# Three reorderings in a fused attention, MLP and token-mixing kernel

### What is the reference?

```python
# attention: B=2, H=8, S=768, D=64; keep = global (8) or local (96 back) keys
scores = scale * q @ k.T + bias(distance, head); a = softmax(where(keep, scores, -1e9))
x = heads_merged(a @ v)                        # (2, 768, 512)
# mlp
xn = (x - mu) / sqrt(var + 1e-6) * g_ln
x = x + relu(xn @ w_ch1) @ w_ch2               # 512 -> 2048 -> 512
# rotation and mixing
theta = x @ w_theta
zr, zi = x * cos(theta), x * sin(theta)
y = einsum('ts,bsd->btd', w_tok_r, zr) + einsum('ts,bsd->btd', w_tok_i, zi)
u = x + y
out = u + relu(u @ w_ch)
```

### What was edited?

Six edits, by stage:

- Head tables: the limits are loaded by the SP queue, first. Of the first pair of heads, ScalarE instead of VectorE writes the half-width tables. `over` comes between the tables.
- Head order: the first masks of block 5 stand before `xnT_low`, the second behind it, the exps one step sooner; the norm's Newton steps stand four steps later; 5 and 2 dummy matmuls where there were 8 and 3.
- The first weights (`w1`, first quarter) are loaded in two halves, behind the loads of block 4, each with a semaphore of its own.
- Rotation: on TensorE tile t's transposes come before theta of tile t-1; on VectorE tile t's low part before theta's rounding.
- Mixing: all products but P2 take two inner tiles for each bank in turn (6 matmuls instead of 3), and ring slots are released by two.
- The add of P1, the second product, is spread over steps 3, 4 and 5 of the loop of apart sums.

```diff
-WARM = (8, 2, 2, 1, 3)
+WARM = (5, 2, 2, 1, 2)
-        SECOND_MASKS_AT[1], EXPS_AT[1], SECOND_EXPS_AT[2] = 5, 5, 5
+        EXPS_AT[0], SECOND_EXPS_AT[2] = 5, 5
+        def load_first(eng, half):
+            cs = slice(half * DC // 2, (half + 1) * DC // 2)
+            eng.dma_start(raw[:, 0, cs, :], w1[:, 0:FQ].rearrange("(c p) n -> p c n", p=P)[:, cs, :]).then_inc(
+                first_loaded[half], 16)
...
+            sp.dma_start(lim_i[:, :], limits).then_inc(const_loaded, 16)
             load_qk(0)
...
-            load_raw(sp, 0)
             load_qk(4)
+            for half in range(2):
+                load_first(sp, half)
...
-            dve.sem_inc(dist_ready, 1)
-            for h in range(2):
-                table(nc.vector, bias1, dist1[:, :], h, tables_ready)
-            for h in range(2):
-                table(nc.vector, bias0, dist0[:, 0:P], h, tables_ready)
+            table(nc.vector, bias1, dist1[:, :], 1, tables_ready)
...
-            for bias, dist in ((bias1, dist1[:, :]), (bias0, dist0[:, 0:P])):
-                for h in range(4, 6):
+            for bias, dist, hp in ((bias0, dist0[:, 0:P], 0), (bias1, dist1[:, :], 2), (bias0, dist0[:, 0:P], 2)):
+                for h in range(2 * hp, 2 * hp + 2):
...
+            masks(dve, 5, (0,))
             dve.wait_ge(gain_loaded, 16)
             for d in range(DC):
                 xnT_low(dve, 0, d)
-            masks(dve, 5, (0,))
+            masks(dve, 5, (1,))
...
-                if s == 3:
+                if s == 7:
                     norm_newton(dve, 0)
-                if s - 2 in STATS_AT:
-                    norm_newton(dve, STATS_AT[s - 2])
+                if s - 6 in STATS_AT:
+                    norm_newton(dve, STATS_AT[s - 6])
...
         def rotation_tensor(pe, t):
+            if t < TT:
+                pe.wait_ge(ch_added, CT * CHUNKS * LATE + t + 1)
+                ... transposes of tile t, moved up unchanged
             if 1 <= t < TT + 1:
                 m = t - 1
                 ... theta of tile m
...
+            PARTS_OF_P1 = {3: (0, 1), 4: (2,), 5: (3,)}
             for s in range(TILES + 1):
                 if s < TILES:
                     apart_sum(s)
+                if s in PARTS_OF_P1:
+                    add(P1, ds=PARTS_OF_P1[s])
                 if s >= 1:
                     apart_low(s - 1)
-            add(P1)
             add(P3)
...
-                for s in range(TILES):
-                    k = j * TILES + s
+                group = 1 if j == P2 else 2
+                for first in range(0, TILES, group):
+                    tiles = range(first, first + group)
                     if j == P2:
-                        rotation_tensor(pe, TILES + 1 + s)
+                        rotation_tensor(pe, TILES + 1 + first)
                     for d in range(DC):
...
+                        for s in tiles:
+                            k = j * TILES + s
+                            if d == 0:
+                                pe.wait_ge(part_loaded[k % RING], 16 * (k // RING + 1))
+                                pe.wait_ge(split, s + 1)
+                            for m, (zt, low_part) in enumerate(((high, 0), (high, 1), (low, 0))):
+                                last = nc.tensor.matmul(...)
+                        if first + group == TILES:
                             last.then_inc(y_mm, 1)
-                    if s < TILES - 1:
-                        last.then_inc(ring_used, 1)
+                    if first + group < TILES:
+                        last.then_inc(ring_used, group)
```

### What did one profiled run look like?

How to read it: one execution, slowest core, us unless ns; L and a number is a source line. 1 busy time by engine, 2 the same in 40 slices (tenths; PEclk the granted TensorE clock), 3 DMA queues, 4 the chain that set the end, 5 groups by cost and what they waited for, 6 DMA issues and landing times.

```text
span 520.4 us, 8774 instructions
## 1 busy us (share of the span) xinstructions
PE 511.6 (98%) x3326; PEld 466.5 (90%) x3326; DVE 282.9 (54%) x700; ACT 181.6 (35%) x455; POOL 260.7 (50%) x254
## 2 busy tenths in 40 slices
PE   8999999999999999999999999999999998999997
PEld 6788899889988998999889998888888998999997
DVE  7875757558557553322221322155555899995242
ACT  6654454354443521111101220265576323331010
POOL 5892733214404000799999889531345559920000
PEclk9999999999999999999999999999999999999999
DMA  8953044221320003047736625530022566637232
GB/s 242 306 205 89 1 159 159 63 79 41 93 69 0 23 0 122 8 155 274 272 123 240 249 96 213 212 122 1 1 60 64 147 185 164 194 99 216 64 117 91
DMA packets 27691, 65.27 MB, mean 125 GB/s; under 512 B 2816, under 2 KB 12032, under 8 KB 26112
## 3 DMA queue, kind: packets, MB, share of 16 engines
q1 hardware_dynamic: 27504, 64.70, 37.9%
q10 hardware_dynamic: 144, 0.00, 0.0%
HBM read 45.03 MB, written 19.66 MB: 124 GB/s over the span
## 4 chain that ended last, share of the span: by engine, by line
PE 86%; DVE 7%; ACT 3%; issue 2%; POOL 1%; DMA 0%; DVEq 0%; ACTq 0%
PE bank L1091 13%; PE bank L1071 13%; PE bank L1301 13%; PE bank L1319 12%; PE bank L1819 11%; PE bank L1854 6%; PE bank L1591 5%; PE bank L619 4%; PE bank L599 3%; PE bank L572 2%; PE bank L582 1%; DVE apart L1744 1%; DVE apart L1747 1%; PE bank L1001 1%; PE bank L538 1%
## 5 line engine op out<-in xcount | busy, mean ns | idle before, releaser
L1071 PE MATMUL bank<-xnT,w1h 128*128 128x256 f32 x384 | 73.3, 290 | 0.3 <-issue 0.3
L1301 PE MATMUL bank<-xnT,w1h 128*128 128x384 f32 x256 | 65.2, 335 | 0.0
L1071 PEld LDWEIGHTS bank<-xnT,w1h 128*128 128x128 f32 x384 | 59.7, 190 | 2.9 <-issue 1.2
L1071 PE MATMUL bank<-xnT,w1l 128*128 128x256 f32 x192 | 54.2, 282 | 0.0
L1819 PE MATMUL bank<-ring,z_hi 128*128 128x384 f32 x192 | 49.5, 338 | 0.1
L1282 ACT ACTIVATE hTh<-bank 128x384 fp32r<-128x384 f32 x32 | 15.5, 491 | 95.7 <-PE bank L1301 95.7
L522 ACT ACTIVATE sp_buf<-sp_buf,row_max 128x256 f32<-128x256 f32 (+1 forms) x96 | 46.0, 482 | 8.1 <-DVE row_max L463 8.1
L1301 PEld LDWEIGHTS bank<-xnT,w1h 128*128 128x128 f32 x256 | 46.4, 188 | 0.6
L1259 DVE SCALAR_TENSOR_TENSOR hTl<-bank,hTh 128x384 fp32r<-128x384 f32 x32 | 17.7, 557 | 50.7 <-ACT hTh L1282 50.7
L1301 PE MATMUL bank<-xnT,w1l 128*128 128x384 f32 x128 | 42.9, 335 | 0.0
L993 POOL TENSOR_TENSOR rstd<-rtmp,minus_half 128x2 f32<-128x2 f32 x6 | 4.4, 727 | 76.4 <-DVE rtmp L965 76.4
(11 more groups left out here) (173 smaller groups left out, 1285.1 us busy)
## 6 DMA issues: line engine op xcount, KB each, us to landing
ring<-tok_parts SPq DMA_DIRECT2D x42, 384.0 KB, 3.5
tok_parts<-tok_mixed SPq DMA_DIRECT2D x6, 1536.0 KB, 5.7
raw<-w SPq DMA_DIRECT2D x8, 1024.0 KB, 6.5
tok_parts<-tok_plain SPq DMA_DIRECT2D x6, 1152.0 KB, 5.2
tok_sb<-wtokT SPq DMA_DIRECT2D x6, 768.0 KB, 6.8
v_sb<-vwin SPq DMA_DIRECT2D x16, 256.0 KB, 2.9
k_sb<-kcols SPq DMA_DIRECT2D x16, 200.0 KB, 4.2
q_sb<-qT SPq DMA_DIRECT2D x24, 128.0 KB, 4.1
```

The source lines that it names most:

```text
L1071: last = nc.tensor.matmul(bank_of(n)[:, 0:AN], wt[q][:, d, f * P:(f + 1) * P], xnT[:, AT * c:AT * c + AT, low, d, :], start=(d, m) == orde ...
L1301: last = nc.tensor.matmul(h_bank[f % 2][:, 0:CN], wt[slot][:, d, fs], tokens(low, d), start=first, stop=(d == DC - 1 and wt is w1l))
```

### What were the times without the change?

| what | value |
|---|---|
| median of 3 runs | 523.39 us (521.75 to 523.79) |
| profiled execution | 522.16 us, span 520.4 us |
| PE (TensorE) busy | 511.6 us, 98% |
| DVE (VectorE) busy | 282.9 us, 54% |
| ACT (ScalarE) busy | 181.6 us, 35% |
| POOL (GpSimd) busy | 260.7 us, 50% |
| granted TensorE clock | 9 (tenths, 9 is 90% or more) in all 40 slices |
| chain that ended last | PE 86%, DVE 7%, ACT 3%, issue 2%, POOL 1% |

### What did the forecast say?

TensorE was taken to bound the kernel, busy 511.6 of 520.4 us. Gains of 0.4 + 1.3 + 0.1 (head), 0.3 (rotation) and 1.4 (mixing) make 3.5 us: 523.4 to 519.9 us, range 518.0 to 522.2.

### Faster or slower?

New time over old: 1.0078, so slower.

The changed kernel takes 526.57 us (median of 6 runs, 526.05 to 527.87), the kernel before 522.62 us in the same comparison. The ratio is 1.0078, 95% interval 1.0056 to 1.0100: it is slower by 4 us, where 3.5 us faster was forecast. (The forecast starts from 523.39 us, a median of three runs of the kernel before; with three more it is 522.62 us.) The profiled execution of the changed kernel took 527.4 us, its span is 525.6 us.

The account below looks back on a forecast made before the run.

Parts of the forecast that it names:

- the rotation was forecast as a gain of 0.3 us: Rotation: theta behind the next transposes gives the splits 2.8 us more cover; TensorE waits only 0.4 us, so 0.3 us gained.
- Mixing, forecast as 1.4 us: Mixing: TensorE's whole 1.4 us wait before the product of the apart sums goes, through spread adds and pairs.
- The pairs, of which only a gain was counted: Mixing: with pairs, the third product's first bank ends 1.5 us sooner; part of the 1.4 us.
- the later products gain nothing: Mixing: the products after the apart product have no waits, so the change gains nothing there.
- Head, forecast as 1.8 us: Head: 0.4 us for the first masks, 1.3 us for block 5's masks, 0.1 us for a dropped dummy matmul.
- the first masks begin: Head: two of four table writes move from VectorE to ScalarE, so the first masks wait less; about 0.4 us saved.
- The other term: Head, about 24 to 31 us: block 5's masks ahead of the low parts start the exps some 1.3 us sooner; 1.3 us.
- The early dummies: Head: the early dummy matmuls lie beside a wait for loads; no gain or loss was counted for dropping them.
- Slower was given 6 in 100: Whole kernel: slower by over 0.5% had chance 0.06, within 0.5% 0.34, faster by over 0.5% 0.60.

### Why was the prediction wrong?

**The main cause.** The kernel is 4.0 us slower (526.57 against 522.62 us) because of the two new orders in the rotation, theta behind the next tile's transposes on TensorE and the rounding behind the low part on VectorE: where VectorE and ScalarE set the pace there, a tile takes 6.54 us instead of 5.74. With both orders alone in the kernel before it took 526.18 us, 3.8 us more; with both alone taken out of the changed kernel it took 522.55 us.

**The step that failed: the rotation was forecast as a gain of 0.3 us, and it cost 3.8.** The prediction looked at one wait of TensorE, 0.4 us for the low part of a tile, and reckoned that theta behind the next tile's transposes gives that low part 2.8 us more. It did: that wait is gone. But two loops run there, and both got longer.
- VectorE and ScalarE turn in a loop: high part of x, its low part, angle, low part of z, absolute value, sines, high part of z, next high part of x. It took 5.74 us a tile, 0.4 us over the 5.3 us that TensorE has to do for one, so TensorE's wait was small. The change moved the rounding (0.69 us), which had run in a pause of VectorE ahead of the low part, behind it and so into this loop: 6.54 us. The prediction never priced this edit. With VectorE's new order alone the kernel took 525.95 us, 3.4 us more by the ratio of 1.0065.
- Theta now stands behind transposes that wait for a copy, which waits for GpSimd's product two tiles back, which waits for theta two tiles back. That chain was there before, but theta wasn't in its way. With TensorE's new order alone a turn took 11.71 us for two tiles, 5.86 for one, and the kernel 525.04 us, 2.8 us more. The prediction counted what theta no longer waits for, and not what it now stands behind. Together the two cost little more than either, since the slower loop sets the step.

**Mixing, forecast as 1.4 us: about nothing.** With both mixing edits alone the kernel took 522.30 us, ratio 1.0007 (0.9991 to 1.0022). The prediction had the adds of the second product fit into the second by which an apart sum is longer beside GpSimd's operation, 1.60 us instead of 0.61 (VectorE's combination of two rotated tiles, for the mixing's fourth product). That was right in kind and wrong in place: ahead of the low part they push that operation, which reads two operands from SBUF, into GpSimd's work (1.41 us instead of 0.69). With most of the same adds behind the low part, and nothing else changed, the 1.4 us wait was gone and the kernel took 521.39 us against 522.40. The pairs, of which only a gain was counted, release four ring slots by two: a transfer of 4.4 to 5.1 us for 4.17 us of matmuls, 0.7 to 1.3 us of new waits. That the later products gain nothing was right, but they could lose.

**Head, forecast as 1.8 us: 0 as made, 0.7 us at best.** With the head's change alone the kernel took 522.83 us against 522.24 (ratio 1.0001, 0.9983 to 1.0018), and with all its dummies kept 521.76 us against 522.42. In the traces the first masks begin 0.13 us earlier, at 6.79 instead of 6.92, not 0.4. VectorE's last table ends at 5.99 instead of 6.91 us, but the first mask starts 0.8 us behind it, in five traces with this head alike, whether the first scores began at 4.01 or at 4.75 us. One chain that runs there shows the queue entries of VectorE for a value that is read ahead of the masks (0.29, 0.22 and 0.04 us); before, such entries lay between the tables and at their end. The other term, 1.3 us for the masks of block 5 ahead of the low parts, was right in kind: with the dummies kept the chain stays on TensorE from 24 us on, and the scores that followed the stall begin at 31.17 instead of 32.24 us. That is 1.1 us, the earlier start included; 0.8 us are left at 48.6 us. No run changes these masks alone. The early dummies were called harmless. Fewer of them alone are (522.40 us); with the rest of the head's change single executions reach 523.62 us where with all dummies they end at 522.26, but the kernel before reaches as far with all of its dummies, so what the missing ones do there stays open.

**Slower was given 6 in 100.** The loss lay in the rotation, where only a gain was priced; with the head's change alone no loss is shown. What should have raised the chance was in the profile of the kernel before: a stretch of the chain, from 367.3 to 386.0 us, that runs from VectorE to ScalarE and back while TensorE is "busy". There the order of those two engines set the time: 5.74 us a tile before, 6.54 with the rounding behind the low part.

### What carries over to other kernels?

Where the chain runs over two helping engines in a loop whose step is just above what TensorE needs, write the loop down and ask of each reordering which operation enters it; an operation of 0.7 us that ran in a pause costs its length in every step. Putting an instruction behind others gives its operands more time only if those others don't wait themselves: it then starts no sooner than they do. Before ring slots are released in groups, compare the time of a group's transfers with that of the matmuls of the group that still holds slots (4.4 to 5.1 us against 4.17 us here, with two groups; more slots were not tried). And work to fill VectorE's waits beside GpSimd has to be put where the operations that read two operands from SBUF don't slide into them (a low part went from 0.69 to 1.41 us here, adds stayed at 0.28).

### What did the runs show of the hardware?

In the kernel before, VectorE operations of 128x512 with two SBUF inputs took 0.69 us, and 1.59 to 1.67 us where they began, in the loop of apart sums, 0.55 to 0.63 us into a GpSimd operation on SBUF (1.67 us at 414.65, the operation from 414.10 to 415.78 us), while adds out of PSUM, 128x128, beside GpSimd's operations stayed at 0.28 us. An operation of 128x512 with one of its two inputs in PSUM stayed at 0.69 us beside a GpSimd multiplication (the low part x2Tl at 379.45 us, the multiplication from 378.06 to 380.59 us). A free place in VectorE's time was therefore one for a kind of operation here, not for any.

In one execution of the changed kernel the matmuls between 8 and 12 us took nearly twice as long as in the other traces (the same eight: 1.65 and 0.93 us), though the table of windows gives a granted clock of 1.00 for each stretch there. What made them slow no run shows. Lengths in the head differ between executions elsewhere too: in kernels whose head is the same, with eight dummies ahead, the first 16 matmuls of the scores took 1.58 us in one execution (the kernel before) and 2.63 us in another (VectorE's order alone), and that cost nothing there, since the next eight began at 8.18 and at 8.15 us. How often matmuls stay slow to 12 us, and whether fewer dummies or later keys have a part in it, no run here shows; one trace with both of them was fast from 8.02 us on.
